# An fp32 LSH attention, expert and channel-mix kernel: TensorE does its weighted sums ahead of the transposes of a slot

**Profiler page.** How to read it: one execution, slowest core, us unless ns; L and a number is a source line. 1 busy time by engine, 2 the same in 40 slices (tenths; PEclk the granted TensorE clock), 3 DMA queues, 4 the chain that set the end, 5 groups by cost and what they waited for, 6 DMA issues and landing times. The chain is left out here.

```text
span 591.6 us, 9786 instructions
## 1 busy us (share of the span) xinstructions
PE 553.1 (93%) x3328; PEld 437.6 (74%) x3328; DVE 389.6 (66%) x781; ACT 329.6 (56%) x705; POOL 72.8 (12%) x85
## 2 busy tenths in 40 slices
PE   7899999999999999798989999977798979999997
PEld 6677776776777676596768988566677958978986
DVE  2877777777777765624453466458887994894481
ACT  2888888877888877426764646425642530440420
POOL 2000000000000010000321010112083420310000
PEclk8999999999999999899999999997999989999999
DMA  6654535353544360223322112002430001000001
GB/s 179 171 144 111 142 100 159 78 158 90 146 122 114 105 220 3 72 54 68 76 53 46 39 42 54 2 1 59 123 104 36 19 0 37 18 2 35 19 1 53
DMA packets 25635, 45.18 MB, mean 76 GB/s; under 512 B 4096, under 2 KB 11776, under 8 KB 25472
## 3 DMA queue, kind: packets, MB, share of 16 engines
q1 hardware_dynamic: 25200, 43.94, 27.6%
q10 hardware_dynamic: 400, 0.79, 0.5%
HBM read 17.97 MB, written 4.72 MB: 38 GB/s over the span
## 5 line engine op out<-in xcount | busy, mean ns | idle before, releaser
L642 DVE TENSOR_REDUCE smin<-score 128x1 f32<-128x768 f32 x96 | 91.9, 957 | 40.8 <-PE score L475 36.3
L559 ACT ACTIVATE prob<-score,sbias,ssc 128x768 f32<-128x768 f32 x96 | 95.4, 994 | 11.2 <-DVE sbias L645 8.5
L573 ACT COPY probT<-turned 128x384 f32<-128x384 f32 x144 | 63.9, 479 | 36.4 <-PE turned L487 36.4
L487 PE MATMUL turned<-ident,prob 128*128 128x128 f32 x576 | 78.7, 272 | 0.7 <-ACT probT L573 0.7
L474 PE MATMUL score<-khh,qhl 128*128 128x384 f32 x192 | 73.8, 385 | 3.4 <-ACT prob L559 3.1
L487 PEld LDWEIGHTS turned<-ident,prob 128*128 128x128 f32 x576 | 68.5, 141 | 5.4 <-issue 1.7
L507 PE MATMUL mixed<-probT,v_nat 128*64 128x384 f32 x360 | 67.8, 498 | 0.0
L475 PE MATMUL score<-klm,qm 128*128 128x384 f32 x192 | 64.7, 337 | 0.0
L474 PEld LDWEIGHTS score<-khh,qhl 128*128 128x128 f32 x192 | 36.0, 188 | 30.2 <-issue 25.2
L1423 PE MATMUL score<-m_h,wk_h 128*128 128x384 f32 x128 | 45.3, 354 | 8.0 <-DVE m_l L1541 4.2
L1423 PE MATMUL score<-m_h,wk_l 128*128 128x384 f32 x128 | 44.2, 345 | 0.0
(11 more groups left out here) (156 smaller groups left out, 1171.4 us busy)
## 6 DMA issues: line engine op xcount, KB each, us to landing
khh<-qhl SPq DMA_DIRECT2D x30, 192.0 KB, 3.2
qk<-in_qT_dram SPq DMA_DIRECT2D x16, 192.0 KB, 3.3
klm<-lo SPq DMA_DIRECT2D x16, 192.0 KB, 3.4
qhl<-lo SPq DMA_DIRECT2D x16, 192.0 KB
v_nat<-in_v_dram SPq DMA_DIRECT2D x8, 384.0 KB, 3.3
out_dram<-res SPq DMA_DIRECT2D x12, 256.0 KB, 2.0
qk<-in_kT_dram SPq DMA_DIRECT2D x15, 192.0 KB, 3.6
qm<-qhl SPq DMA_DIRECT2D x15, 192.0 KB, 3.4
```

The costliest lines, as they stand in the source:

```text
L487: ins = pe.transpose(turned[half][:, j * P:(j + 1) * P], prob[s % 2][:, half, j * P:(j + 1) * P], ident[:, :])
L559: act.activation(prob[s % 2][:, :, :], score[s % 2][:, :, 0:HALF], ACT.Exp, bias=sbias[:, s % 2, :], scale=ssc[:, s % 2, :], accum_out=ssu ...
L573: act.copy(*turned_copy(p, s, half)).then_inc(probT_act, 1)
L642: dve.tensor_reduce(smin[:, b, :], score[b][:, :, 0:HALF], AX.XY, ALU.min).then_inc(min_ready, 1)
```

**Starting point.**

| what | value |
| --- | --- |
| time, median of three runs (lowest to highest) | 592.52 us (591.72 to 593.0) |
| the profiled execution: its time, its span | 593.42 us, 591.6 us |
| mean granted TensorE clock over the span | 0.986 |
| TensorE busy over the span | 553.1 us (93%) |
| VectorE / ScalarE / GpSimd busy over the span | 389.6 (66%) / 329.6 (56%) / 72.8 us (12%) |
| between 80 and 120 us: TensorE / VectorE / ScalarE busy | 40.00 / 30.58 / 31.68 us of 40 |
| TensorE idle ahead of L474 (score) and L487 (transposes), whole span | 3.4 and 0.7 us |
| L559 exponential, mean; its row-sum read between 40 and 230 us, mean | 994 ns; 193 ns |

**Reference program.**

```python
# q, k, v: (2, 8, 768, 64) float32; proj: (64, 6)
def _attn_ref(q, k, v, proj):
    q_bits = (np.einsum('bhsd,dk->bhsk', q, proj) > 0)
    k_bits = (np.einsum('bhsd,dk->bhsk', k, proj) > 0)
    q_bucket, k_bucket = np.sum(q_bits * powers, -1), np.sum(k_bits * powers, -1)
    mask = q_bucket[:, :, :, None] == k_bucket[:, :, None, :]
    scores = np.where(mask, scale * np.matmul(q, k.transpose(0, 1, 3, 2)), -1e9)
    attn = np.exp(scores - scores.max(-1, keepdims=True))
    attn = attn / (attn.sum(-1, keepdims=True) + 1e-9)
    return np.matmul(attn, v)

x = _moe_ref(attn_out, ...)      # 4 causal experts, top 2
return _moe2_ref(x, ...)         # token shift, relu^2 mix, sigmoid gate
```

**Modification.** In a slot that holds a mix (the even slots of the steps from the second on), TensorE's program has score, mix, transposes in place of score, transposes, mix. In the last step, which has no scores, the mix of slot 0 comes ahead of that slot's transposes. No operation is added or removed, and no wait is changed; each wait moves with its operation.

```diff
                         if scores_in(p):
                             score_tile(p, s, i)
+                        if mixes_in(p):
+                            weigh(p, s, i)
                         if turns(p, s):
                             turn(p, s, 0, i)
                             turn(p, s, 1, i)
-                        if mixes_in(p):
-                            weigh(p, s, i)
```

**After the run.** Change in run time: +0.37%.

| | before | with the change |
| --- | --- | --- |
| median of 8 runs each (lowest to highest) | 592.99 us (591.72 to 594.08) | 594.63 us (593.95 to 598.04) |
| the profiled execution: its time, its span | 593.42 us, 591.6 us | 594.38 us, 592.6 us |
| start of the last mix of the first stage in the trace | 240.58 us | 242.76 us |

The ratio is 1.0037 with a 95% interval of 1.002 to 1.0053: slower by 2.2 us (1.2 to 3.1), the ratio times 593. The means of the runs (592.97 and 595.18 us) give the same 2.2 us, the medians in the table 1.64. In the profiled pair the last mix of the first stage starts 2.18 us later, while the spans differ by only 1.0 us.

A forecast was written before the change was run, and what follows sets the result against it. The prediction took TensorE as the bound and the change to cost slack: 2.8 us in fourteen first slots, some tenths in plain pairs, about 0.3 in the last step, about 3 us in all, giving 595.5 us, range 591.6 to 600.0.

The forecast's parts named there:

- TensorE is the bound, and an order alone takes nothing off it: From 80 to 120 us TensorE never idles; two slots repeat every 4.36 us, and the same matmuls stay.
- The loop: Score, mix, half the transposes, copy, exponential, hand-over through the PSUM buffer: 4.30 to 4.40 us against 4.36, hardly any loss.
- some tenths: The plain pairs' part of the forecast loss: some tenths of a us in all.
- In the first slot of each head: VectorE's work delays the odd exponential to 7.45 us, wanted at 7.34: some 0.2 us with hand-over, fourteen slots, 2.8 us.
- The sum of 3 us: Total forecast loss: 2.8 us in fourteen first slots, some tenths in plain pairs, about 0.3 in the last step.
- The last step: About 0.3 us lost where the second transposes wait for copies that the mix used to cover.
- The other side: Switches between matmul shapes cost 0.05 us less in each of 48 slots, slack never bites: 590.1 us; chance of faster 0.13.

**Why the prediction was right, and where its terms were off.**

Forecast were 595.5 us, 3 us more than before; measured are 594.63 us, by the ratio of the runs 2.2 us more. The direction and the mechanism, slack that is lost, came out; the size was near in part by luck, as two terms of the sum were off to opposite sides.

The main cause of the 2.2 us is a loop that had slack and lost it. A score tile may enter its PSUM buffer only when the exponential of two slots before has read that buffer. With the mix ahead of the transposes, the exponential of an even slot starts 1.0 us later (3.32 us behind the start of its score in place of 2.32), and the next score stands for 0.1 us in each plain pair, that is, a pair of slots in which TensorE has only scores, transposes and the mix: 4.44 to 4.45 us a pair in place of 4.35 to 4.36. With the read of the row sum taken out of the exponential, which shortens the loop, a plain pair of the changed order went back to 4.35 to 4.36 us and the kernel to 592.42 us, while the order of before gained nothing in its steps. Over seven steps the loss comes to 1.79 us in the trace, and the last step adds 0.39.

- *TensorE is the bound, and an order alone takes nothing off it.* Right. With the row sum left out of the loop, the two orders took 592.42 and 592.56 us, and the plain pair took 4.35 to 4.36 us in both; a step of 12 slots took 27.98 us with the mix first and 28.05 with it last.
- *The loop (score, mix, transposes, copy, exponential, next score) would come to 4.30 to 4.40 us against TensorE's period of 4.36, so a plain pair loses hardly anything.* Here a term was too small: 4.45 was measured. The score took 0.92 us until the mix, where 0.81 (until transposes) was set down; the mix 1.44; until the copy 0.58, not 0.53; the copy until the exponential 0.38, not 0.43; the exponential, its read and the hand-over 1.14, as forecast (1.09 to 1.19). The new switch from score to mix, 0.1 us, was priced with the row of another switch. So the plain pairs carry nearly all of the loss, not some tenths. With the mix moved only in the slots of these pairs a step grew from 28.05 to 28.31 us, all of the change's 0.28 but 0.02; with it moved only in the other three slots a step took 28.06.
- *In the first slot of each head VectorE, whose copy, low part and denominators come ahead of the odd minimum, would make the odd exponential late by 0.2 us, 2.8 us in all.* Wrong in size: nothing was lost there beyond what any plain pair lost. VectorE's work does move, and the odd exponential there waits 1.06 us for its bias, as the timeline of the kernel with the change has it:

```profile
152.49 1.01 DVE L609 SCALAR_TENSOR_TENSOR lo<-qk,scale_qk,qhl 128x768 fp32r<-128x768 f32 x1
...
153.73 0.95 DVE L642 TENSOR_REDUCE smin<-score 128x1 f32<-128x768 f32 x1
...
154.96 0.99 ACT L559 ACTIVATE prob<-score,sbias,ssc 128x768 f32<-128x768 f32 x1 [1.06 <-DVE sbias L645]
...
155.85 0.19 ACT L559 ACTIVATION_READ_ACCUMULATOR prob<-score,sbias,ssc 128x1 f32 x1
...
156.15 0.19 PEld L474 LDWEIGHTS score<-khh,qhl 128*128 128x128 f32 x1
```

  But that exponential and its read end at 156.04, 7.27 us behind the start of the even score (148.77) and not 7.45, and the odd score begins at 156.15, where TensorE's program brings it. The pair from slot 0 to slot 2 lost 0.09 us like the other plain pairs. With the hand-over of 0.06 us that the even score shows, VectorE had about 0.05 us to spare. The sum of 3 us came near by luck: this term was too large and the plain pairs' too small.
- *The last step would lose 0.3 us, since the second transposes wait for copies that the mix used to cover.* Right: 0.39 us, and that wait, which was not there before, is 0.33 us.
- *The other side: cheaper switches save 0.05 us a slot and the lost slack never bites, 590.1 us.* The slack did bite. Of the saving the pairs in which TensorE has other work too, so that the loop doesn't limit them, show a part: 0.03 us from slot 2 to 4 and 0.05 from slot 10 to 0. From slot 4 to 6 0.08 us were lost instead; half of it stands ahead of the hash, whose weight load begins 0.21 us behind the transposes' instead of 0.17, just after the ScalarE copy of the denominators, which now comes behind the late exponential. That this copy is the cause was read from the trace alone and not tried.

**What to carry to other kernels.**

Before work is moved ahead of something that another engine waits for, add up the whole loop through the shared buffer, with its hand-overs, and set it against the period of the engine that bounds the kernel: here the order was nearly free where the loop was shorter, and where it was 0.1 us longer that was paid in each round. Price a switch between matmul shapes with rows of that switch. When a bound engine reads as fully busy in two traces, compare the distance between two equal instructions of neighbouring rounds; that showed 0.09 us a round which no busy share and no list of waits named.

**What the runs showed of the hardware.**

The read of an exponential's row sum, 0.19 to 0.20 us as a row, starts 0.12 us before the exponential's recorded end in the loop shown (143.53 against 142.65 + 1.00; median 0.10), so that leaving it out shortened the loop by only 0.1 us (4.45 to 4.35).

The first weight load of the mix starts 0.17 us behind the last one of transposes and 0.26 us behind the last one of scores (idle times of its rows before and after the change); between scores and transposes no such gap stands (143.37 against 143.19 + 0.19 before the change). Behind the last load of a mix it is 0.60 us in either order. The Trainium skill, "TensorEngine Tiling (Array Packing)", section Key Properties, says that a change of the tiling mode drains TensorE; the mix writes 64 of the 128 output rows at a time (128*64 in its rows), the scores and transposes all 128. The gaps of 0.17 and 0.26 us agree with that, though no run here separates a drain from other causes of a gap.
